# Order of the low and high halves where the second mixture of a fused attention and two-mixture kernel begins

## Chip, cores and metric

The kernel runs on one core of one Trainium2 chip. The metric is the time of one execution on the device, in microseconds (us). Less is better.

## What is computed

The reference is a chain of three stages, here without its shapes' bookkeeping:

```python
q_s = softmax(q, axis=-1); k_s = softmax(k, axis=2)          # 4 batches, 8 heads, 576 tokens, 64 wide
x = (q_s @ (k_s^T @ v)) laid out as 2304 x 512
x = (((x @ w1) * (x @ w2)) @ w3) @ w_out                      # first mixture, d_ff 1024
out = sum over e of p[:, e] * (relu(x @ w1[e]) @ w2[e])       # second mixture, 4 experts, d_ff 1024
```

All is in float32. The kernel makes each float32 product of three matmuls on fp32r operands: an operand is split in a high half (a copy rounded to fp32r) and a low half (the operand less its high half), and high x high, high x low and low x high are added up in PSUM.

## The kernel before

**Blocks and forms.** The 2304 tokens are three pairs of two blocks of 384 (`NPB` is 3, `TB` 384). A product of a weight block with one pair is made as a two-by-two block product in Winograd's form: seven products in place of eight. Each works on one of seven forms of the pair's activations: B11, B21, B22 (quarters of `whole[pb]`), and T1 to T4 (T1 and T3 are differences of quarters; T2 is a quarter less T1, T4 a quarter less T2). The seven forms of weights are A11, A12, A22 and S1 to S4. A form of activations is 128 x 768. It takes, for T1 to T4, a difference (`t_form`), then a high half on ACT (`form_hi`, L555), then a low half (`form_lo`, L888 on DVE, L399 on POOL). `t_form` is L878 on DVE and L407 on POOL. High half of a form done counts `f_hi`, low half `f_ready`; TensorE waits for `f_ready` before the first product that uses the form.

**Units.** The first mixture has `NM` = 24 units (weight block m, pair pb). The last six are (6,0), (7,0), (6,1), (7,1), (6,2), (7,2), units 18 to 23. Its result y goes back into `whole[pb]`: `mix_add(n)` (L958, eight additions out of PSUM) ends the pair's y at units 19, 21 and 23. The second mixture takes y as its input; `form_hi(3, ...)`, `form_hi(4, ...)` and `form_hi(5, ...)` (and likewise the other helpers) make the forms of y of pairs 0, 1 and 2. `y_for_form` is the wait for that: the old form's last product and the pair's last `mix_add`.

**Slots.** TensorE runs slot after slot. Slot n of the first mixture (`mix_slot` of TensorE) is: product A11 of unit n, products A22 and S4 of unit n-1, S2 and A12 of unit n, eight output tiles of unit n-1, S1 and S3 of unit n. One product is six matmuls of 384 columns, an output tile three. Slot 24 uses the first forms of pair 0 of y in the place of unit 24. The slots of the second mixture, e = 1 to 48 (slot 25 is e = 1), are A11(e), A22 and S4 of e-1, S2(e), six output tiles of the projection (`project`, 512 columns), A12, S1, S3. Pair 0's forms of y are used from slot 24 on (A22's T4 and S4's B22 in slot 25), pair 1's from slot 25, pair 2's from slot 26. S4 of unit n-1 waits for `c22_ready`, count n: `c22_part(n)` on DVE (L909) adds the snapshot `snap[:, 2]` (ACT, L558, after S3 of unit n-1 and so after slot n-1) to `Z_BANK` and writes `W_BANK`; S4 then writes on `Z_BANK`.

**DVE's slot.** `mix_slot(n)` on DVE is `mix_c22(n-1)` (which is `c22_part(n)`), `gate(n-1, 0)` (L926), `a_second(n-1)` (L949), `gate(n-1, 1)`, two `gate_lo` (L932), `mix_add(n-1)` and `a_first(n)` (L941). TensorE's output tiles 0 and 4 wait for the first and second `gate_lo`. In the second mixture `finish_c` holds `c22_part`, the three low halves of the relu (L977) and `c12_part` (L983), `begin_c` is `c11_part` (L989) and a relu low half, and `add_out` adds tiles of the projection to `acc` (L1015, L1017) and thereby frees their banks.

**ACT's slot.** `mix_begin(n)` is `snap_p7(n-1)`, `snap_p1(n)` and `gate_hi(n-1, 0)`; `mix_end(n)` is `snap_p6(n)` and `gate_hi(n-1, 1)`. `slot_begin` is the same for the second mixture, with the high halves of the relu (L609).

**Order.** The order of each engine is written out by hand: nothing is planned at build time. Each engine works strictly in its own order, so a step that waits holds all behind it. POOL makes the forms of weights too (`weight_sums`, `weight_form`, L379 and L381, and `u2_rows`). The load of the first `u2` on SP's queue waits for the weight form S4 of block 8.

Of the kernel before, what the change touches and what calls it, by code (L numbers as in the profile page):

```python
# [13 lines left out]
def attention_then_two_mixtures(nc, q, k, v, moe_w12, moe_w3t, moe_w_out, probs, exp_w1, exp_w2, out):  # L14
# [16 lines left out]
    NPB = NB // 2  # L31
    NM = KF * NPB
# [85 lines left out]
    with ExitStack() as ctx:  # L118
        def sem(name):
            return ctx.enter_context(nc.semaphore(name))  # L120
# [29 lines left out]
        t_raw = [[sem(f"t_raw{pb}_{i + 1}") for i in range(4)] for pb in range(NPB)]  # L150
# [18 lines left out]
        B11, B21, T1, T2, T3, T4, B22 = range(7)  # L169
# [61 lines left out]
        def y_for_form(engine, pb, form):  # L231
            engine.wait_ge(prod[USER[form]], LAST[pb] + 1)
            engine.wait_ge(mix_added, MIX_TILES * (LAST[pb] + 1 - NPB))

        def t_parts(pb, form):

            if form == T1:
                return quarter(pb, 1, 0), quarter(pb, 0, 0)
            if form == T2:
                return quarter(pb, 1, 1), xf_raw[pb][:, T1, LO]  # L240
            if form == T3:
                return quarter(pb, 1, 1), quarter(pb, 1, 0)
            return quarter(pb, 0, 1), xf_raw[pb][:, T2, LO]
# [88 lines left out]
        def _(pool):  # L332
# [37 lines left out]
            def weight_form(m, form):  # L370

                pool.wait_ge(u1_in, (m + 1) * 16)
                of = sums[:, SUM_OF[form]] if form in SUM_OF else WHOLE_OF[form]
                to = uf_of(m)
                if m == KF - 1:
                    pool.wait_ge(w_split, KF - 2)
                elif m:
                    pool.wait_ge(prod[form], users_of(m - 2 if m == KF else m - 1))
                nc.gpsimd.tensor_scalar(to[:, form, HI], of, 1.0, 0.0, ALU.mult, ALU.add).then_inc(pool_hi, 1)  # L379
                pool.wait_ge(pool_hi, m * 7 + MADE.index(form) + 1)  # L380
                nc.gpsimd.tensor_tensor(to[:, form, LO], of, to[:, form, HI].bitcast(F32), ALU.subtract).then_inc(form_ready[form], 1)  # L381
# [13 lines left out]
            def form_lo(u, form):  # L395

                pb = u % NPB
                pool.wait_ge(f_hi[pb][form], u // NPB + 1)
                nc.gpsimd.tensor_tensor(xf[pb][:, form, LO], of_form(pb, form), xf[pb][:, form, HI].bitcast(F32),  # L399
                                        ALU.subtract).then_inc(f_ready[pb][form], 1)  # L400

            def t_form(u, form):

                pb = u % NPB
                y_for_form(pool, pb, form)
                whole_, less = t_parts(pb, form)
                nc.gpsimd.tensor_tensor(xf_raw[pb][:, form, LO], whole_, less, ALU.subtract).then_inc(t_raw[pb][form - T1], 1)  # L407

# [56 lines left out]
            form_lo(3, B22)  # L465
            form_lo(4, B11)
            weight_form(KF, A11)
            weight_form(KF, S2)
            t_form(4, T3)
            weight_form(KF, A12)  # L470
            form_lo(4, B21)
            for form in (S1, S3, A22, S4):
                weight_form(KF, form)
            pool.wait_ge(mix_ready, MIX_TILES * NM)
            u2_rows(0)
            form_lo(4, B22)
            form_lo(5, B11)
            form_lo(5, B21)
            form_lo(5, B22)
            pool.wait_ge(u2_ready, 1)  # L480
# [8 lines left out]
        def _(act):  # L489
# [56 lines left out]
            def form_hi(u, form):  # L546

                pb = u % NPB
                if form not in PLACE:
                    act.wait_ge(t_raw[pb][form - T1], u // NPB + 1)  # L550
                elif u < NPB:
                    x_for_form(act, pb, form)
                else:
                    y_for_form(act, pb, form)
                nc.scalar.activation(xf[pb][:, form, HI], of_form(pb, form), ACT.Copy).then_inc(f_hi[pb][form], 1)  # L555
# [41 lines left out]
            def mix_begin(n):  # L597
                snap_p7(n - 1)
                snap_p1(n)
                gate_hi(n - 1, 0)  # L600
# [10 lines left out]
            def relu_c11(e):  # L611
                act.wait_ge(c11_ready, NM + e + 1)
                relu_hi(C11, 0, 0, Y_BANK)
# [140 lines left out]
            mix_end(NM - 3)  # L754
            form_hi(3, T1)
            form_hi(3, T2)
            form_hi(3, B21)
            mix_begin(NM - 2)
            form_hi(3, B22)
            mix_end(NM - 2)  # L760
            form_hi(3, T3)
            form_hi(3, T4)
            mix_begin(NM - 1)
            form_hi(4, B11)
            mix_end(NM - 1)
            form_hi(4, B21)
            form_hi(4, B22)
            mix_begin(NM)
            form_hi(4, T2)
            mix_end(NM)  # L770
            form_hi(4, T1)
            form_hi(4, T3)
            relu_c11(0)
            slot_begin(1, 1)
            form_hi(5, B11)
            form_hi(5, B21)
            form_hi(4, T4)
            form_hi(5, T1)
            form_hi(5, T2)
            relu_c11(1)  # L780
# [25 lines left out]
        def _(dve):  # L806
# [61 lines left out]
            def t_form(u, form):  # L868

                pb = u % NPB  # L870
                if u < NPB:
                    x_for_form(dve, pb, form)
                else:
                    y_for_form(dve, pb, form)
                if form in (T2, T4):
                    dve.wait_ge(t_raw[pb][0 if form == T2 else 1], u // NPB + 1)
                whole_, less = t_parts(pb, form)
                nc.vector.tensor_tensor(xf_raw[pb][:, form, LO], whole_, less, ALU.subtract).then_inc(t_raw[pb][form - T1], 1)  # L878

            def form_lo(u, form):  # L880

                pb = u % NPB
                if form == T1:
                    dve.wait_ge(t_raw[pb][1], u // NPB + 1)
                if form == T2:
                    dve.wait_ge(t_raw[pb][3], u // NPB + 1)
                dve.wait_ge(f_hi[pb][form], u // NPB + 1)
                nc.vector.tensor_tensor(xf[pb][:, form, LO], of_form(pb, form), xf[pb][:, form, HI].bitcast(F32),  # L888
                                        ALU.subtract).then_inc(f_ready[pb][form], 1)
# [15 lines left out]
            def c22_part(n):  # L905

                dve.wait_ge(snapped[2], n)
                dve.wait_ge(prod[S1], n)
                nc.vector.tensor_tensor(W_BANK[:, 0:TB], Z_BANK[:, 0:TB], snap[:, 2, :], ALU.add).then_inc(c22_ready, 1)  # L909

            def mix_c22(n):

                if n:
                    dve.wait_ge(g_lo, 2 * n)
                c22_part(n + 1)
# [41 lines left out]
                    to = whole[pb][:, t // KD, t % KD, :]  # L957
                    nc.vector.tensor_tensor(to, O_BANK[(MIX_TILES * n + t) % TT][:, 0:TB], to, ALU.add).then_inc(mix_added, 1)  # L958

            def mix_slot(n, ahead=True, added=False):  # L960

                if not added:
                    mix_c22(n - 1)
                gate(n - 1, 0)
                a_second(n - 1)
                gate(n - 1, 1)
                gate_lo(n - 1, 0)
                gate_lo(n - 1, 1)
                if n > NPB:
                    mix_add(n - 1)  # L970
                if ahead:
                    a_first(n)
# [15 lines left out]
                dve.wait_ge(prod[A12], n)  # L988
                nc.vector.tensor_tensor(Y_BANK[:, 0:TB], Y_BANK[:, 0:TB], snap[:, 0, :], ALU.add).then_inc(c11_ready, 1)  # L989

            def finish_c(e, par):

                n = e + NM
                c22_part(n)
                relu_lo(C22, 1, 1, W_BANK, e)
                relu_lo(C21, 1, 0, X_BANK[1 - par], e)
                dve.wait_ge(snapped[1], n)
                c12_part(n)
                relu_lo(C12, 0, 1, Z_BANK, e)

            def begin_c(e):

                c11_part(e + NM + 1)
                relu_lo(C11, 0, 0, Y_BANK, e + 1)
# [114 lines left out]
                    shares()  # L1119
            t_form(3, T1)  # L1120
            t_form(3, T2)
            mix_slot(NM - 3)
            t_form(3, T4)
            form_lo(3, T2)
            mix_slot(NM - 2)
            form_lo(3, T1)
            form_lo(3, T3)
            form_lo(3, T4)
            mix_slot(NM - 1)
            t_form(4, T1)  # L1130
            t_form(4, T2)
            mix_c22(NM - 1)
            t_form(4, T4)
            mix_slot(NM, ahead=False, added=True)
            nc.vector.memset(token[:, 0:1], 0.0).then_inc(acc_added, O0)
            form_lo(4, T2)
            begin_c(0)
            form_lo(4, T1)
            dve.wait_ge(pchain, 4)
            finish_c(1, 1)  # L1140
            t_form(5, T1)
            add_out(1, 0, 0, True, 0, 3)
            form_lo(4, T3)
            add_out(1, 0, 0, True, 3, 4)
            t_form(5, T2)
            add_out(1, 0, 0, True, 4, 5)
            t_form(5, T4)
            add_out(1, 0, 0, True, 5, 6)
            begin_c(1)
            form_lo(4, T4)  # L1150
            form_lo(5, T2)
            finish_c(2, 0)
            t_form(5, T3)
            add_out(2, 1, 0, True, 0, 2)
            form_lo(5, T1)
# [9 lines left out]
            with dve.Fori(1, NG // 2 - 1) as gp:  # L1165
                for s in range(1, 2 * NPB + 1):
                    e = gp * (2 * NPB) + s
# [3 lines left out]
            for s in range(1, 2 * NPB - 1):  # L1171
                e = NE - 2 * NPB + s
# [435 lines left out]
```

## Time and profile before

| | us |
|---|---|
| median of 3 runs (1130.61 to 1131.31) | 1130.66 |
| profiled execution: its own time | 1130.66 |
| profiled execution: span | 1128.1 |
| TensorE busy (matmul) | 1113.7 |
| DVE busy | 699.7 |
| ACT busy | 318.3 |
| POOL busy | 394.9 |

The span runs from the first to the last instruction that the profile holds; 2.6 us of the profiled execution's own time lie around it. TensorE's granted clock is 0.9 of full speed or more in all of the page's 40 slices. A busy matmul row overlaps the next one: a row of 384 columns lasts 0.33 us, and the next begins 0.17 us after it. So whether TensorE stands still is read from the starts of successive rows.

### The profile page before, as it was taken

What the parts mean: (1) busy time and instruction counts of PE and PEld (TensorE: products, weight loads), DVE (VectorE), ACT (ScalarE), POOL (GpSimd) and SP (SyncE); (2) the same over time, 40 slices, a digit from 0 to 9 for tenths busy, and PEclk for the clock granted to TensorE, in tenths of its full rate; (3) what the DMA queues carried; (4) which work ended last, traced back from release to release, by engine and by line L of the source; (5) the groups of instructions that cost most, each with busy time, mean ns of one, the idle gap of its engine ahead of it and who ended that gap; (6) DMA issues with size and microseconds to landing.
All of it is one profiled execution on the core that took longest, in us unless ns stands there. A gap on an engine that the chain in (4) does not pass through costs nothing.

```text
span 1128.1 us, 16828 instructions
## 1 busy us (share of the span) xinstructions
PE 1113.7 (99%) x6160; PEld 1020.3 (90%) x6160; DVE 699.7 (62%) x1085; ACT 318.3 (28%) x641; POOL 394.9 (35%) x509
## 2 busy tenths in 40 slices
PE   8999999999999899999999999999999999999998
PEld 7878999999999889889999889998899998899987
DVE  6779676676768875555555555555555555555555
ACT  5778621212124331112221122211122211222111
POOL 1580633334444743314223132341323423234210
PEclk9999999999999999999999999999999999999999
DMA  7840000000000101001000010010100101001012
GB/s 294 314 159 1 20 20 1 19 20 19 20 20 1 56 1 38 19 19 37 19 19 23 15 37 19 19 37 0 37 19 19 37 0 37 19 19 37 1 56 112
DMA packets 12605, 46.77 MB, mean 41 GB/s; under 512 B 1552, under 2 KB 1552, under 8 KB 11536
## 3 DMA queue, kind: packets, MB, share of 16 engines
q1 hardware_dynamic: 12560, 46.18, 11.7%
q8 instruction: 27, 0.44, 0.2%
q14 instruction: 18, 0.15, 0.0%
HBM read 41.46 MB, written 4.72 MB: 41 GB/s over the span
## 4 chain that ended last, share of the span: by engine, by line
PE 93%; DVE 3%; POOL 1%; issue 1%; ACT 1%; DMA 1%; SPq 0%; DVEq 0%; ACTq 0%
PE bank L1192 31%; PE bank L1194 30%; PE bank L1193 30%; PE bank L1236 1%; DVE whole L958 1%; PE bank L1262 1%; POOL qb L342 1%; DMA wout_raw<-in_moe_w_out 1%; PE bank L1249 1%; DVE qsum L845 0%; PE bank L1221 0%; DVE xf L888 0%; DVE xf_raw L878 0%; POOL qb L349 0%; DVE kneg L823 0%
## 5 line engine op out<-in xcount | busy, mean ns | idle before, releaser
L1192 PE MATMUL bank<-xf,uf 128*128 128x384 f32 x966 | 324.5, 336 | 3.9 <-DVE bank L909 2.1
L1194 PE MATMUL bank<-xf,uf 128*128 128x384 f32 x966 | 323.4, 335 | 0.0
L1193 PE MATMUL bank<-xf,uf 128*128 128x384 f32 x966 | 323.1, 334 | 0.0
L1017 DVE SCALAR_TENSOR_TENSOR acc<-bank,pg,acc 128x512 f32<-128x512 f32 x270 | 202.7, 751 | 168.9 <-PE bank L1194 168.9
L609 ACT ACTIVATE hT<-bank 128x384 fp32r<-128x384 f32 x192 | 93.9, 490 | 502.7 <-DVE bank L989 429.0
L1194 PE MATMUL bank<-u,hT 128*128 128x512 f32 x576 | 225.1, 391 | 0.0
L1193 PE MATMUL bank<-u,hT 128*128 128x512 f32 x576 | 224.9, 391 | 0.0
L1192 PE MATMUL bank<-u,hT 128*128 128x512 f32 x576 | 224.0, 389 | 0.0
L1192 PEld LDWEIGHTS bank<-xf,uf 128*128 128x128 f32 x966 | 181.4, 188 | 9.4 <-issue 5.9
L1193 PEld LDWEIGHTS bank<-xf,uf 128*128 128x128 f32 x966 | 181.4, 188 | 1.9
L1194 PEld LDWEIGHTS bank<-xf,uf 128*128 128x128 f32 x966 | 181.3, 188 | 0.0
L558 ACT ACTIVATE snap<-bank 128x384 f32<-128x384 f32 x216 | 106.1, 491 | 229.9 <-PE bank L1194 229.9
L977 DVE SCALAR_TENSOR_TENSOR hT<-bank,hT 128x384 fp32r<-128x384 f32 x192 | 106.9, 558 | 98.2 <-ACT hT L609 93.6
L379 POOL TENSOR_SCALAR uf<-stage 128x256 fp32r<-128x256 f32 x69 | 28.7, 416 | 389.1 <-PE bank L1194 389.0
L1194 PEld LDWEIGHTS bank<-u,hT 128*128 128x128 f32 x576 | 108.1, 188 | 22.6
L1193 PEld LDWEIGHTS bank<-u,hT 128*128 128x128 f32 x576 | 108.1, 188 | 21.6
L1192 PEld LDWEIGHTS bank<-u,hT 128*128 128x128 f32 x576 | 108.2, 188 | 21.4
L958 DVE TENSOR_TENSOR whole<-bank,whole 128x384 f32<-128x384 f32 x168 | 87.1, 556 | 3.9 <-PE bank L1194 3.9
L909 DVE TENSOR_TENSOR bank<-bank,snap 128x384 f32<-128x384 f32 x72 | 40.7, 565 | 69.6 <-ACT snap L558 68.3
L381 POOL TENSOR_TENSOR uf<-sums,uf 128x256 fp32r<-128x256 f32 x92 | 68.1, 740 | 7.7
L379 POOL TENSOR_SCALAR uf<-sums 128x256 fp32r<-128x256 f32 x92 | 39.7, 431 | 54.8 <-PE bank L1194 54.7
L1194 PE MATMUL bank<-g,wf 128*128 128x384 f32 x168 | 56.4, 335 | 0.0
(106 smaller groups left out, 1188.2 us busy)
## 6 DMA issues: line engine op xcount, KB each, us to landing
stage<-in_exp_w SPq DMA_DIRECT2D x16, 512.0 KB, 3.3
u_raw<-in_exp_w SPq DMA_DIRECT2D x15, 512.0 KB, 3.3
kT<-in_k SPq DMA_DIRECT2D x4, 1152.0 KB, 8.6
qb<-in_q SPq DMA_DIRECT2D x6, 768.0 KB, 7.2
out<-acc SPq DMA_DIRECT2D x18, 256.0 KB, 2.0
vb<-in_v SPq DMA_DIRECT2D x4, 1024.0 KB, 5.8
stage<-in_moe_w SPq DMA_DIRECT2D x8, 512.0 KB, 3.3
stage<-in_moe_w3t SPq DMA_DIRECT2D x4, 512.0 KB, 3.4
```

Source lines behind the costliest of these rows:

```text
L342: nc.gpsimd.tensor_tensor(raw, raw, qmax[i % 2][:].unsqueeze(2).broadcast_to((P, TT * H, D)), ALU.subtract).then_inc(q_shifted, 1)
L379: nc.gpsimd.tensor_scalar(to[:, form, HI], of, 1.0, 0.0, ALU.mult, ALU.add).then_inc(pool_hi, 1)
L381: nc.gpsimd.tensor_tensor(to[:, form, LO], of, to[:, form, HI].bitcast(F32), ALU.subtract).then_inc(form_ready[form], 1)
L558: nc.scalar.activation(snap[:, i, :], ps[:, 0:TB], ACT.Copy).then_inc(snapped[i], 1)
L609: nc.scalar.activation(hT[:, HI, j, th, :], ps[:, 0:TB], ACT.Relu).then_inc(hi_done[blk], 1)
L909: nc.vector.tensor_tensor(W_BANK[:, 0:TB], Z_BANK[:, 0:TB], snap[:, 2, :], ALU.add).then_inc(c22_ready, 1)
L958: nc.vector.tensor_tensor(to, O_BANK[(MIX_TILES * n + t) % TT][:, 0:TB], to, ALU.add).then_inc(mix_added, 1)
L977: nc.vector.scalar_tensor_tensor(hT[:, LO, j, th, :], ps[:, 0:TB], 0.0, hT[:, HI, j, th, :].bitcast(F32), ALU.max, ALU.subtract).then_inc( ...
L1017: nc.vector.scalar_tensor_tensor(acc[:, tile, :], O_BANK[t % TT], scale, acc[:, tile, :], ALU.mult, ALU.add).then_inc(acc_added, 1)
L1192: nc.tensor.matmul(ps, w_hi_, x_hi_, start=start, stop=False, skip_group_check=onto)
L1193: nc.tensor.matmul(ps, w_hi_, x_lo_, start=False, stop=False, skip_group_check=onto)
L1194: return nc.tensor.matmul(ps, w_lo_, x_hi_, start=False, stop=stop, skip_group_check=onto)
```

## The change

DVE's `mix_slot` is split in `mix_c22` and `mix_rest`, so that forms can stand between or around them, and `finish_c` can leave out its `c22_part`. The orders of POOL, ACT and DVE from slot 21 to slot 26 are changed. The `t_form` of T4 of the last pair goes from DVE to POOL, with a wait for T2's difference. Nothing is added to or taken from what is computed, and TensorE's order and SP's stay as they are.

```diff
@@ POOL
                 y_for_form(pool, pb, form)
+                if form == T4:
+                    pool.wait_ge(t_raw[pb][1], u // NPB + 1)
@@ POOL's order
             form_lo(4, B11)
             weight_form(KF, A11)
+            t_form(4, T3)
             weight_form(KF, S2)
-            t_form(4, T3)
+            form_lo(4, B21)
             weight_form(KF, A12)
-            form_lo(4, B21)
             for form in (S1, S3, A22, S4):
                 weight_form(KF, form)
             pool.wait_ge(mix_ready, MIX_TILES * NM)
             u2_rows(0)
             form_lo(4, B22)
             form_lo(5, B11)
+            t_form(5, T4)
             form_lo(5, B21)
             form_lo(5, B22)
@@ ACT's order
             mix_end(NM - 3)
             form_hi(3, T1)
             form_hi(3, T2)
+            form_hi(3, T3)
+            form_hi(3, T4)
             form_hi(3, B21)
             mix_begin(NM - 2)
             form_hi(3, B22)
             mix_end(NM - 2)
-            form_hi(3, T3)
-            form_hi(3, T4)
+            form_hi(4, B11)
             mix_begin(NM - 1)
-            form_hi(4, B11)
+            form_hi(4, B21)
             mix_end(NM - 1)
-            form_hi(4, B21)
+            form_hi(4, T1)
+            form_hi(4, T2)
+            mix_begin(NM)
             form_hi(4, B22)
-            mix_begin(NM)
-            form_hi(4, T2)
             mix_end(NM)
-            form_hi(4, T1)
             form_hi(4, T3)
+            form_hi(4, T4)
             relu_c11(0)
             slot_begin(1, 1)
             form_hi(5, B11)
             form_hi(5, B21)
-            form_hi(4, T4)
             form_hi(5, T1)
@@ DVE
-            def mix_slot(n, ahead=True, added=False):
-                if not added:
-                    mix_c22(n - 1)
+            def mix_slot(n):
+                mix_c22(n - 1)
+                mix_rest(n)
+            def mix_rest(n, ahead=True):
                 gate(n - 1, 0)
...
-            def finish_c(e, par):
+            def finish_c(e, par, added=False):
                 n = e + NM
-                c22_part(n)
+                if not added:
+                    c22_part(n)
@@ DVE's order
             t_form(3, T1)
             t_form(3, T2)
-            mix_slot(NM - 3)
+            mix_c22(NM - 4)
             t_form(3, T4)
+            mix_rest(NM - 3)
             form_lo(3, T2)
-            mix_slot(NM - 2)
             form_lo(3, T1)
+            mix_c22(NM - 3)
             form_lo(3, T3)
+            mix_rest(NM - 2)
             form_lo(3, T4)
-            mix_slot(NM - 1)
             t_form(4, T1)
+            mix_c22(NM - 2)
             t_form(4, T2)
+            mix_rest(NM - 1)
+            t_form(4, T4)
+            form_lo(4, T2)
             mix_c22(NM - 1)
-            t_form(4, T4)
-            mix_slot(NM, ahead=False, added=True)
+            form_lo(4, T1)
+            mix_rest(NM, ahead=False)
             nc.vector.memset(token[:, 0:1], 0.0).then_inc(acc_added, O0)
-            form_lo(4, T2)
             begin_c(0)
-            form_lo(4, T1)
             dve.wait_ge(pchain, 4)
             finish_c(1, 1)
+            add_out(1, 0, 0, True, 0, 1)
+            form_lo(4, T3)
+            add_out(1, 0, 0, True, 1, 2)
             t_form(5, T1)
-            add_out(1, 0, 0, True, 0, 3)
-            form_lo(4, T3)
+            add_out(1, 0, 0, True, 2, 3)
+            form_lo(4, T4)
             add_out(1, 0, 0, True, 3, 4)
             t_form(5, T2)
             add_out(1, 0, 0, True, 4, 5)
-            t_form(5, T4)
+            begin_c(1)
             add_out(1, 0, 0, True, 5, 6)
-            begin_c(1)
-            form_lo(4, T4)
+            c22_part(NM + 2)
             form_lo(5, T2)
-            finish_c(2, 0)
+            finish_c(2, 0, added=True)
             t_form(5, T3)
```

## Rows read from the trace of the kernel before

**Rows 1.** The page: busy time of each engine over the span.
```profile
PE 1113.7 (99%) x6160; PEld 1020.3 (90%) x6160; DVE 699.7 (62%) x1085; ACT 318.3 (28%) x641; POOL 394.9 (35%) x509
```
**Rows 2.** Waits of TensorE over the whole span: total us, times, longest us.
```profile
PE bank L1192 <- DVE bank L909: 3.4, 2, 2.1
```
**Rows 3.** Timeline of TensorE, slots 21 to 26: start, duration, idle before in brackets.
```profile
334.23 0.33 PE L1192 MATMUL bank<-xf,uf_last 128*128 128x384 f32 x1
...
345.69 0.33 PE L1192 MATMUL bank<-xf,uf 128*128 128x384 f32 x1
...
352.27 0.34 PE L1194 MATMUL bank<-g,wf_last 128*128 128x384 f32 x1
352.64 0.45 PE L1192 MATMUL bank<-g,wf_last 128*128 128x384 f32 x1
...
359.34 0.34 PE L1194 MATMUL bank<-xf,uf 128*128 128x384 f32 x1
359.71 0.44 PE L1192 MATMUL bank<-xf,uf 128*128 128x384 f32 x1
...
371.15 0.34 PE L1194 MATMUL bank<-xf,uf_last 128*128 128x384 f32 x1
372.81 0.44 PE L1192 MATMUL bank<-xf,uf_last 128*128 128x384 f32 x1 [1.33 <-DVE bank L909]
...
384.59 0.34 PE L1194 MATMUL bank<-xf,uf 128*128 128x384 f32 x1
387.00 0.41 PE L1192 MATMUL bank<-xf,uf 128*128 128x384 f32 x1 [2.07 <-DVE bank L909]
...
402.45 0.34 PE L1194 MATMUL bank<-xf,uf 128*128 128x384 f32 x1
402.91 0.41 PE L1192 MATMUL bank<-xf,uf 128*128 128x384 f32 x1
```
**Rows 4.** Timeline of DVE, slots 21 to 25.
```profile
335.24 0.56 DVE L909 TENSOR_TENSOR bank<-bank,snap 128x384 f32<-128x384 f32 x1
...
344.28 0.55 DVE L941 TENSOR_TENSOR a_sb<-bank,snap 128x384 f32<-128x384 f32 x1
...
352.02 4.08 DVE L958 TENSOR_TENSOR whole<-bank,whole 128x384 f32<-128x384 f32 x8 [0.52 <-PE bank L1194]
...
356.49 2.69 DVE L888 TENSOR_TENSOR xf<-xf_raw,xf 128x768 fp32r<-128x768 f32 x3
...
369.89 2.39 DVE L878 TENSOR_TENSOR xf_raw<-whole,xf_raw 128x768 f32<-128x768 f32 x1
372.20 0.55 DVE L909 TENSOR_TENSOR bank<-bank,snap 128x384 f32<-128x384 f32 x1
...
383.69 2.69 DVE L888 TENSOR_TENSOR xf<-xf_raw,xf 128x768 fp32r<-128x768 f32 x1
386.30 0.55 DVE L909 TENSOR_TENSOR bank<-bank,snap 128x384 f32<-128x384 f32 x1
...
392.12 0.75 DVE L1015 TENSOR_SCALAR acc<-bank,pg 128x512 f32<-128x512 f32 x1 [0.52 <-PE bank L1194]
393.48 0.75 DVE L1015 TENSOR_SCALAR acc<-bank,pg 128x512 f32<-128x512 f32 x1 [0.61 <-PE bank L1194]
```
**Rows 5.** Timeline of ACT: high halves in slot 21, snapshot in slot 25.
```profile
339.34 1.58 ACT L555 ACTIVATE xf<-xf_raw 128x768 fp32r<-128x768 f32 x2
...
383.07 0.49 ACT L558 ACTIVATE snap<-bank 128x384 f32<-128x384 f32 x1
```
**Rows 6.** Timeline of POOL: T3's difference in slot 21, a low half in slot 23.
```profile
340.34 1.87 POOL L407 TENSOR_TENSOR xf_raw<-whole 128x768 f32<-128x768 f32 x1
...
368.90 2.56 POOL L399 TENSOR_TENSOR xf<-whole,xf 128x768 fp32r<-128x768 f32 x1
```
**Rows 7.** Timelines of POOL and DVE near 122 us.
```profile
122.01 1.46 POOL L360 TENSOR_TENSOR sums<-stage 128x256 f32<-128x256 f32 x1
...
122.80 1.49 DVE L888 TENSOR_TENSOR xf<-xf_raw,xf 128x768 fp32r<-128x768 f32 x1
```

## The prediction

> **What bounds the kernel now.** I read the page first: TensorE is busy for 1113.7 us [rows 1] of a span of 1128.1, so only what keeps TensorE standing can be won. Then TensorE's waits: one line stands out, two waits on DVE's L909, `c22_part`, 3.4 us in all [rows 2]. Then TensorE's timeline, by the starts of rows. The pitch of a 384-column row is 0.17 us. An unhindered slot takes 345.69 - 334.23 = 11.46 us for 66 matmuls, so a product takes 1.04 and S4 is due 2.08 after its slot begins [rows 3]. Gaps beyond the pitch: 1.66 - 0.17 = 1.49 us before S4 in slot 24, 2.24 before S4 in slot 25, 0.29 before S4 in slot 26, 0.20 before S4 in slot 23 and 0.20 at an output tile in slot 22 [rows 3]. The first row behind each lasts 0.41 to 0.45 in place of 0.33 [rows 3], about 0.1 more each. Sum 4.4 + 0.5 = 4.9 us. Some 0.3 at the output tiles of slot 24, too thinly spread for a row of its own, makes 5.2. That is the ceiling: 0.46%. Outside slots 22 to 27 the change touches nothing.
>
> DVE's timeline says why S4 waits. A form pass of 768 columns lasts 0.95 and three in a row 2.69, a pitch of 0.87. In slot 25 `c22_part` runs at 386.30, behind a pass that took 2.69 by itself; in slot 24 at 372.20, behind one that took 2.39 [rows 4]. Those long ones are the point. POOL's low half at 368.90 took 2.56 [rows 6]; POOL's difference of the same size, with DVE on PSUM, took 1.87 [rows 6]. POOL was held about 0.7 us until DVE's earlier pass ended; then DVE's pass issued at 369.89 stood until POOL ended at 371.46, and took 0.82 from there to 372.28 [rows 4, 6]. So a DVE pass with both inputs in SBUF and a POOL pass shut each other out, whole pass by whole pass. And when both queues are full they take turns: POOL's pass of 122.01 ends at 123.47, and DVE's, issued back to back at 122.80, ends at 124.29, 0.82 later; it did not go ahead of the waiting POOL [rows 7].
>
> The Trainium skill (SBUF — State Buffer, section on the two separate sides) says that such a DVE operation and a GpSimd operation take one port pair exclusively, for the whole instruction. The trace agrees. Were the passes only slowed in proportion, the collisions below would cost less than half and the time would come out near the second rival's.
>
> **The change, part by part.** I follow the engines from slot 21, whose beginning is unchanged, with the durations above.
>
> *Slot 21.* T4's difference of pair 0 goes between `c22_part` at 335.24 [rows 4] and the first gate. The gate must wait for A22, two products after 334.23, so to 336.3 and some latency; a pass begun at 335.71 lets it begin at 336.58. Hidden, cost 0. If it were not, at most 0.87 on the gate, and `gate_lo` has the rest of the slot.
>
> *Boundary 21 to 22.* DVE ends `a_first` with the next start at 344.75 [rows 4] and now does the low halves of T2 and T1 ahead of `c22_part`, where before it did one difference and one low half with POOL idle. But ACT's order moves POOL's B21 into this stretch. T1's and T2's high halves end at 340.92 [rows 5] (pitch 0.74); T3's must wait for POOL's difference, 340.34 + 1.87 = 342.21 [rows 6], and is followed by T4's and then B21's: 342.3 + 0.74 + 0.74 + 0.84 = 344.6. POOL's low half of B21 so starts at 344.7, at the same moment as DVE's T2. Whoever wins, they take turns: if DVE wins, T2 ends at 345.7, POOL at 347.4, T1 at 348.2; if POOL wins, it ends at 346.5, T2 at 347.35, T1 at 348.2. `c22_part` ends at 348.7, S4 starts at 348.8. It was due at 345.69 + 2.08 = 347.77. Cost 1.0 + 0.1 = 1.1 us. Bounds: 0 if T1 follows T2 at once (`c22_part` ends 347.05), 1.9 if a whole POOL pass also lies ahead of the second one. I take 1.1, the turns of [rows 7]. Behind `c22_part` stands T3's low half (0.87) and then the gate: gate at 349.5, its high half 350.1, `gate_lo` 351.2 to 351.8, TensorE's output tiles due at 352.0. Hidden by 0.2. The slot ends 0.9 later than before (1.1, less the old 0.3, which I take as hidden, plus rounding); if the old 0.3 stays, because something else made it, 1.2.
>
> *Boundary 22 to 23.* The additions of slot 22 (eight in 4.08 [rows 4]) end the y of pair 1. ACT at once makes B11's high half, 0.84, which used to come after the next slot's gate; POOL's low half wants to start 0.9 after the last addition. DVE is then in T4's low half, and T1's difference of pair 1 stands behind it, both ahead of `c22_part`. T4's low half ends 1.3 after the additions, POOL's pass takes 1.7 from there, T1's 0.82, `c22_part` 0.5. In clock times, with the lag of 0.85: additions end 352.02 + 4.08 + 0.85 = 356.95 [rows 4], POOL issued 357.9, free 358.3 to 360.0, T1 to 360.8, `c22_part` to 361.3, against S4 due at 358.3 + 2.08 = 360.4. Cost 1.0 + 0.1. Bounds again 0 and 1.9. Then T2's difference and the gate follow; with POOL's weight forms taking turns (0.7 a pass) `gate_lo` is late by 0 to 0.3: I take 0.1. Old cost here 0.3, so the lag grows by 0.9 to 1.8 at slot 24's start (371.1 against 369.2).
>
> *Boundary 23 to 24.* Before: 1.6 at S4 and 0.3 at the output tiles, with four passes and POOL's low half of B21 in between. Now T4's difference and T2's low half precede `c22_part`; POOL is in small weight forms. DVE is ready 370.3, two passes and two turns of up to 0.7 bring `c22_part` to an end at 372.7 to 373.6, S4 due 373.2. I take 0.3 in all, with T1's low half, now ahead of the gate, in it. The lag is 1.8 - 1.9 + 0.3 = +0.2 at slot 25.
>
> *Slot 25.* Ahead of `c22_part` there is no form pass any more, only `c11_part` and a relu low half. The snapshot it waits for comes at 383.07 to 383.56 [rows 5]; DVE is free by then, `c22_part` ends near 384.2, due 385.0. The whole 2.24 + 0.1 goes: -2.3.
>
> *Slot 26.* `c22_part` is ahead of T2's low half: -0.4. T3's and T4's low halves and T1's and T2's differences stand between single tiles of `add_out`. A tile comes every 1.36 us (393.48 - 392.12) and costs DVE 0.75, leaving 0.5 to 0.6 [rows 4], while a pass takes 0.87, plus up to 1.85 if POOL's low half of B11 is ahead. Three banks cover this: a tile's bank is wanted 2.7 us after the tile is done. By my count the closest is 0.5 us. Cost 0, and if the cover goes, some 0.5.
>
> *The moved T4 on POOL.* 1.85 on POOL in place of 0.95 on DVE, waiting for T2's difference, by my count at 395.9 (it stands behind four tiles of `add_out`). Queued behind it: the low halves of B21 and B22 of pair 2, then all weight forms of the next weight block. B22's low half waits for ACT anyway (after T3's high half, after DVE's `finish_c`), which I count to 406.7 (both counts are estimates from the pitches above), so POOL has 7 us to spare. Cost 0.
>
> *Other moved steps.* POOL's T3 and B21 ahead of the weight forms S2 and A12: 1.85 later each, needed by TensorE five and more us on. SP's `u2` load waits for the weight form S4, which ends earlier than before, as B11's low half is earlier. Cost 0.
>
> **Sum**: against the profiled execution's 1130.66 (which is also the median): +0.9 (slot 22) +0.9 (slot 23) -1.6 (slot 24) -2.3 -0.4 = **-2.5 us: 1128.2**.
>
> **Rivals.** *Full gain, no collision before S4.* DVE keeps its back-to-back passes together, or ACT and POOL come late enough. Then only 0.3 of slot 24 is left of 5.2: 1125.8. For: in slot 22 the two starts are a tie. Against: either winner gives the same end. Chance 0.15.
>
> *One collision of two.* Either POOL's B21 or B11 misses DVE's stretch: 1.1 less: 1127.1. Chance 0.20.
>
> *Collisions as forecast but dearer*: gates or output tiles late too, or the old 0.3 stays, each 0.3 to 1: 1129.3. Chance 0.17.
>
> *Slower: POOL's passes are ahead of nearly every DVE pass at the three boundaries.* Place: the five POOL passes of forms in slots 21 to 24. Price: 1.85 + 0.1 each, 9.7 in all, less the slack of 0.7 before S4 in each of three slots, 7.6. Less the 5.2 won: +2.4: 1133.1. It decides once four of the five lie ahead of S4 or a gate (two leave a gain, as in my forecast). Against: between them they would have to wait for DVE's stretch, and during the additions, on PSUM, POOL is free to work off its queue. Chance 0.04.
>
> *The change does not do what it says*: in slots 22 and 23 `c22_part` is not ahead of the low halves but behind two passes. That is in the forecast; it is why less than the ceiling comes.
>
> **Numbers.** Forecast 0.44, its own range 1127.7 to 1128.8. Range for 8 in 10: 1125.8 to 1129.8. The bound of a measurable difference is 0.2%, 2.3 us: 1128.4. The first two rivals and over half of the forecast lie below it: faster 0.61, within 0.2% 0.35, slower 0.04.
>
> **What would show it.** In the profile after: TensorE's gaps at S4 of slots 25 and 26 gone, slot 24's at 0.3 or less, and two new gaps near 1.1 in slots 22 and 23, each with L909 as releaser; there a DVE L888 and an L878 of 1.8 to 2.8 us beside a POOL L399. If the two gaps are missing, the turns are wrong. If slots 25 or 26 still stand, the step on `finish_c` is. If slot 27 begins late, POOL's queue behind T4 is.

## The result and the profile after

The changed kernel takes 1127.43 us (median of 7 runs, 1127.08 to 1127.51), the kernel before 1130.64 (7 runs beside it, 1129.97 to 1131.69). The ratio is 0.997, with a 95% interval of 0.996 to 0.9979: faster by 3.2 us, 0.3%. The forecast was 1128.2 with a range of 1125.8 to 1129.8, and 0.61 for faster.

The page of the changed kernel: TensorE is busy for 1113.3 us, 0.4 less than before [rows 1], in a span that is 2.6 us shorter, 1125.5. Of the profiled execution's own time, 1127.51, 2.0 us lie around the span, where it was 2.6 before. Waits of TensorE in slots 21 to 26 (engine and line waited for; total us, times, longest):

```profile
PE bank L1203 <- DVE bank L912: 1.6, 2, 0.8
```

Still two waits on `c22_part`, here L912, but 1.6 us in place of 3.4 [rows 2], and they are not the same two. TensorE's timeline (start, duration; in brackets idle before), for S4 of slots 22 and 23:

```profile
347.69 0.34 PE L1205 MATMUL bank<-xf,uf_last 128*128 128x384 f32 x1
348.78 0.45 PE L1203 MATMUL bank<-xf,uf_last 128*128 128x384 f32 x1 [0.75 <-DVE bank L912]
...
360.19 0.34 PE L1205 MATMUL bank<-xf,uf 128*128 128x384 f32 x1
361.35 0.45 PE L1203 MATMUL bank<-xf,uf 128*128 128x384 f32 x1 [0.81 <-DVE bank L912]
```

and for S4 of slots 24, 25 and 26, where the pitch is now whole (0.17):

```profile
373.02 0.34 PE L1205 MATMUL bank<-xf,uf_last 128*128 128x384 f32 x1
373.19 0.34 PE L1203 MATMUL bank<-xf,uf_last 128*128 128x384 f32 x1
...
384.75 0.33 PE L1205 MATMUL bank<-xf,uf 128*128 128x384 f32 x1
384.92 0.33 PE L1203 MATMUL bank<-xf,uf 128*128 128x384 f32 x1
...
400.25 0.33 PE L1205 MATMUL bank<-xf,uf 128*128 128x384 f32 x1
400.43 0.33 PE L1203 MATMUL bank<-xf,uf 128*128 128x384 f32 x1
```

The starts of A11 give the length of each slot, which is how the rest of this text compares kernels (the beginning of an execution varies by some tenths and is left out so). Each such row is one profiled execution. The changed kernel's whole time, in all that follows, is the median above:

| slot | before | after | forecast of the difference | measured |
|---|---|---|---|---|
| 21 | 11.46 | 11.46 | 0 | 0 |
| 22 | 11.74 | 12.50 | +0.9 | +0.76 |
| 23 | 11.81 | 12.82 | +0.9 | +1.01 |
| 24 | 13.38 | 11.73 | -1.6 | -1.65 |
| 25 | 17.88 | 15.51 | -2.3 | -2.37 |
| 26 | 15.97 | 15.54 | -0.4 | -0.43 |
| sum | 82.24 | 79.56 | -2.5 | -2.68 |

Why slots 22 and 23 wait stands in the timelines of DVE and POOL. DVE:

```profile
344.84 3.40 DVE L891 TENSOR_TENSOR xf<-xf_raw,xf 128x768 fp32r<-128x768 f32 x2
348.17 0.55 DVE L912 TENSOR_TENSOR bank<-bank,snap 128x384 f32<-128x384 f32 x1
...
357.34 0.95 DVE L891 TENSOR_TENSOR xf<-xf_raw,xf 128x768 fp32r<-128x768 f32 x1
358.21 2.60 DVE L881 TENSOR_TENSOR xf_raw<-whole 128x768 f32<-128x768 f32 x1
360.74 0.55 DVE L912 TENSOR_TENSOR bank<-bank,snap 128x384 f32<-128x384 f32 x1
```

POOL:

```profile
344.73 1.83 POOL L399 TENSOR_TENSOR xf<-whole,xf 128x768 fp32r<-128x768 f32 x1 [2.42 <-ACT xf L558]
...
357.98 2.02 POOL L399 TENSOR_TENSOR xf<-whole,xf 128x768 fp32r<-128x768 f32 x1 [4.75 <-ACT xf L558]
```

In slot 22 POOL's low half of B21 came 0.1 us ahead of DVE's first pass and ran in its usual time; the two DVE passes together took 3.40 where 1.82 is usual. In slot 23 DVE's pass of 357.34 was first, POOL's of 357.98 had to wait for its end, and then DVE's of 358.21 waited for POOL's, which ended at 360.00, and ended itself 0.81 later: DVE's pass was next in its own queue and still did not go ahead of the waiting POOL.

### The profile page after: what moved, and what is told of

It reads as the page before. It is cut to its first block, busy times and chain, and to the rows that moved or that the text cites. A ratio compares the mean times of both kernels' runs of the same rounds, so it can differ in the third digit from the quotient of the medians.

```text
span 1125.5 us, 16828 instructions
## 1 busy us (share of the span) xinstructions
PE 1113.3 (99%) x6160; PEld 1020.3 (91%) x6160; DVE 700.1 (62%) x1084; ACT 318.5 (28%) x641; POOL 395.7 (35%) x510
## 4 chain that ended last, share of the span: by engine, by line
PE 95%; DVE 3%; POOL 1%; ACT 0%; issue 0%; DMA 0%; SPq 0%; DVEq 0%; ACTq 0%
PE bank L1203 31%; PE bank L1205 31%; PE bank L1204 31%; PE bank L1247 1%; PE bank L1273 1%; POOL qb L342 1%; PE bank L1260 1%; DVE qsum L848 0%; DMA wout_raw<-in_moe_w_out 0%; PE bank L1232 0%; DVE whole L961 0%; DVE xf L891 0%; POOL qb L349 0%; DVE kneg L826 0%; DVE w3t_lo L812 0%
## 5 line engine op out<-in xcount | busy, mean ns | idle before, releaser
L912 DVE TENSOR_TENSOR bank<-bank,snap 128x384 f32<-128x384 f32 x72 | 40.7, 566 | 70.4 <-ACT snap L561 69.0
```

## The experiments

**1. Hold POOL in slot 22.**

```diff
             t_form(3, T3)
+            pool.wait_ge(c22_ready, NM - 2)
             form_lo(3, B21)
```

> The changed kernel with one wait more: POOL starts the low half of B21 of pair 0 only when c22_part of slot 22 is done. Theory (POOL and DVE passes shut each other out and take turns): DVE's two low halves in front of c22_part take 0.95 each in place of 3.40 for both, S4 of slot 22 has no gap (it had 0.9), TensorE's slots 23 to 27 begin 1.1 us earlier, time 1127.4 - 1.1 = 1126.3. Rival (the long DVE passes come of something else than POOL, or the gap of c22_part standing behind two passes at all): the gap stays, 1127.4, or worse by what POOL is late.

Measured: 1126.48 us (1126.39 to 1126.71). Slot 22 takes 11.45 in place of 12.50; slot 23 keeps its gap of 0.98. DVE, the stretch of slot 22:

```profile
344.61 1.82 DVE L892 TENSOR_TENSOR xf<-xf_raw,xf 128x768 fp32r<-128x768 f32 x2
346.34 0.56 DVE L913 TENSOR_TENSOR bank<-bank,snap 128x384 f32<-128x384 f32 x1
346.81 0.95 DVE L892 TENSOR_TENSOR xf<-xf_raw,xf 128x768 fp32r<-128x768 f32 x1
```

and POOL:

```profile
346.98 2.49 POOL L399 TENSOR_TENSOR xf<-whole,xf 128x768 fp32r<-128x768 f32 x1 [4.92 <-DVE bank L913]
```

The two DVE passes still stand in front of `c22_part`, and it is in time: so the gap is not the passes' own. An added wait made the kernel faster by 0.95, with nothing taken out. Now POOL is the one that stands (2.49 in place of 1.85), and nobody needs it soon.

**2. Hold POOL in slot 23.** The same wait, `pool.wait_ge(c22_ready, NM - 1)`, ahead of `form_lo(4, B11)`.

> The changed kernel with one wait more: POOL starts the low half of B11 of pair 1 only when c22_part of slot 23 is done. Theory: T1's difference takes 0.95 in place of 2.60, S4's gap of 1.0 in slot 23 goes, -1.1; POOL's weight forms start about 1 us later against TensorE, which may add up to 0.3 in slot 24: 1126.3 to 1126.7. Rival (something else makes that pass long): 1127.4 or more.

Measured: 1125.86 us (1125.71 to 1126.45). Slot 23 takes 11.47 in place of 12.82 and slot 24 11.56 in place of 11.73: 1.5 us, more than the 0.7 to 1.1 expected. DVE's two differences of pair 1, around `c22_part`:

```profile
358.08 0.95 DVE L882 TENSOR_TENSOR xf_raw<-whole 128x768 f32<-128x768 f32 x1
...
359.42 0.95 DVE L882 TENSOR_TENSOR xf_raw<-whole,xf_raw 128x768 f32<-128x768 f32 x1
```

They took 2.60 and 1.50. With the pass in front of `c22_part` free, the one behind it, in front of the gate, is too, and the 0.26 at the output tiles goes; slot 24's 0.25 at its tiles shrinks as well.

**3. Clear slot 22 by order alone.**

```diff
             form_hi(3, T2)
+            form_hi(3, B21)
             form_hi(3, T3)
             form_hi(3, T4)
-            form_hi(3, B21)
```

> The changed kernel with ACT's high half of B21 of pair 0 back in front of T3's and T4's; no wait added. Theory: POOL's low half of B21 runs at once behind its difference of T3, near 342.3, while DVE adds from PSUM, so nothing collides: the gap of slot 22 goes, 1126.3, the same as with the wait. Rival (a wait on POOL helps by delaying POOL as a whole, not by clearing this one stretch): 1127.4.

Measured: 1126.61 us (1126.47 to 1126.86). Slot 22 takes 11.46. POOL's low half of B21 ran from 342.48 to 344.33, under DVE's additions from PSUM; DVE's passes took 1.82. So it is this one coincidence, made by the change's own move of B21's high half behind T3's and T4's, and not POOL's general lateness.

**4. Both waits.**

> The changed kernel with both waits: POOL's low halves of B21 of pair 0 and of B11 of pair 1 each start behind c22_part of their slot. Theory: the two gaps are separate collisions, so the gains of the single runs add: 0.95 and 1.5 us by the trace, 1127.4 - 2.45 = 1125.0. Rival (what POOL is made late by in slot 22 comes back in slot 23 or 24): 1125.9, no better than the wait in slot 23 alone.

Measured: 1124.74 us (1124.56 to 1125.02), ratio to the kernel before 0.9948 (0.9935 to 0.9962). Slots 21 to 26 take 77.01 in place of 79.56: the gains add up (2.55 against 1.0 + 1.5). TensorE waits for nothing over 0.3 us in this stretch; the windows of slots 22 and 23 (us; busy us of TensorE, its weight loads, DVE, ACT, POOL; granted clock; DMA):

```profile
345.70:357.20 11.50, 11.50 (x68) 11.50 (x67) 10.42 (x19) 3.93 (x7) 4.32 (x2) 1.00 0.01 2
357.20:368.60 11.40, 11.40 (x67) 11.40 (x66) 10.32 (x18) 4.55 (x8) 9.77 (x10) 1.00 0.00 1
```

**5. A version with more.** The order of run 3, the wait of run 2, the low half of T1 of pair 1 behind `finish_c(1, 1)`, and `form_hi(5, B22)` ahead of `form_hi(5, T3)`.

> The changed kernel with four edits: ACT's high half of B21 of pair 0 ahead of T3's (no collision in slot 22), the wait of POOL on c22_part of slot 23, the low half of T1 of pair 1 moved behind finish_c of slot 25, and ACT's high half of B22 of the last pair ahead of T3's. Theory: -1.0 and -1.5 as measured singly; the third takes 0.2 off the gate of slot 24, the fourth the 0.15 by which POOL's first weight form is late in slot 27: 1124.6. Rival (the third puts a pass more among the tiles of add_out and a bank comes late, as with the move of T1 alone in the kernel before): a gap of 0.5 to 0.9 in slot 25's projection, 1125.3.

Measured: 1124.81 us (1124.72 to 1125.06), the same as with the two waits. The rival's gap did not come, but slot 24 keeps 0.1 and slot 27 0.2. No gap longer than that is left in these slots.

**6. T1's low half alone, in the kernel before.**

```diff
             begin_c(0)
-            form_lo(4, T1)
             dve.wait_ge(pchain, 4)
             finish_c(1, 1)
+            form_lo(4, T1)
             t_form(5, T1)
```

> The kernel before with one step moved: DVE's low half of T1 of pair 1 from ahead of c22_part of slot 25 to behind finish_c. Theory: the gap of 2.24 at S4 of slot 25 goes whole (-2.3), but one pass more stands among the tiles of add_out, with POOL's low half of B11 of pair 2 beside it, so begin_c and c22_part of slot 26 come later and the gap of 0.3 there grows to about 1.2: in sum -1.4, 1129.2. Rival (slot 25's gap has more than this pass behind it, so that this alone gives little): above 1130. Third (the tiles of add_out hide the pass): -2.3, 1128.3.

Measured: 1129.25 us (1128.9 to 1130.36), the number that was expected, but the profile does not show the expected way. In it slots 21 to 26 take 81.74 against 82.24, only 0.5 less. The gap at S4 of slot 25 is gone, but one of 0.7 stands in front of A22: T2's low half, still ahead of `c11_part`, took 1.71 beside POOL's pass over `u2`. Slot 26's gap stayed at 0.3. And a bank came late, in TensorE's timeline:

```profile
383.26 0.34 PE L1194 MATMUL bank<-xf,uf 128*128 128x384 f32 x1
384.14 0.44 PE L1192 MATMUL bank<-xf,uf 128*128 128x384 f32 x1 [0.54 <-ACT snap L558]
...
391.28 0.39 PE L1194 MATMUL bank<-u,hT 128*128 128x512 f32 x1
392.40 0.50 PE L1192 MATMUL bank<-u,hT 128*128 128x512 f32 x1 [0.73 <-DVE acc L1015]
```

T1's difference (2.61, held by POOL's low half of B11) stood in front of the first tile of `add_out`. In this execution the one moved pass gives back most of what it wins. But the profiled execution (1129.85) is one of the four longest of ten, 1129.85 to 1130.36; the other six take 1128.9 to 1129.29. What differs in those no profile shows; T2's low half starting just ahead of POOL's pass, as in the profile before, would fit. The change also moves T2's low half two steps up and puts a tile in front of each pass.

**7. T4's difference of the last pair back on DVE.**

```diff
@@ POOL
             form_lo(5, B11)
-            t_form(5, T4)
             form_lo(5, B21)
@@ DVE
             add_out(1, 0, 0, True, 4, 5)
+            t_form(5, T4)
             begin_c(1)
```

> The changed kernel with T4's difference of the last pair back on DVE, behind the fifth tile of add_out in slot 25. Theory (the move to POOL costs and gains nothing): DVE has some 0.8 us to spare before c22_part of slot 26, the pass takes 0.95 and no POOL pass is beside it: 0 to +0.3, 1127.4 to 1127.7. Rival (the move to POOL is what takes away the gap of slot 26): +0.5 or more, with a gap at S4 or at the first projection tile of slot 26.

Measured: 1128.55 us (1128.33 to 1129.01), 1.1 slower than the changed kernel: outside what was expected, and on the rival's side, but the gap is elsewhere. Slot 25 takes 16.22 in place of 15.51, with a gap in front of its sixth projection tile:

```profile
393.29 0.39 PE L1205 MATMUL bank<-u,hT 128*128 128x512 f32 x1
394.08 0.50 PE L1203 MATMUL bank<-u,hT 128*128 128x512 f32 x1 [0.41 <-DVE acc L1020]
```

POOL no longer waits for T2's difference, so its low half of B21 follows that of B11 at once, and DVE's difference of T1, 391.43, took 1.94.

**8. The same, with POOL held.** `pool.wait_ge(t_raw[2][1], 2)` ahead of POOL's `form_lo(5, B21)`.

> The changed kernel with T4's difference of the last pair on DVE again, as in the run before, but POOL still waits for T2's difference of that pair before its low half of B21. Theory (what the move to POOL brought is this hold: without it POOL's low half of B21 runs at 390 to 392.5 beside DVE's difference of T1, and the bank of tile 4 comes late): the gap of 0.55 among the tiles of slot 25 goes, at most 0.1 stays at S4 of slot 26: 1127.4 to 1127.6. Rival (DVE's pass more costs it): 1128.5, the gap stays.

Measured: 1128.67 us (1128.21 to 1129.31). The gap among the tiles went (slot 25 takes 15.51 again), as expected, but the time did not. The collision moved on; DVE's timeline:

```profile
395.88 0.74 DVE L1021 TENSOR_SCALAR acc<-bank,pg 128x512 f32<-128x512 f32 x1
396.54 2.15 DVE L881 TENSOR_TENSOR xf_raw<-whole,xf_raw 128x768 f32<-128x768 f32 x1
398.61 0.55 DVE L994 TENSOR_TENSOR bank<-bank,snap 128x384 f32<-128x384 f32 x1
```

and POOL's:

```profile
396.03 1.84 POOL L399 TENSOR_TENSOR xf<-whole,xf 128x768 fp32r<-128x768 f32 x1 [5.48 <-DVE xf_raw L881]
```

T2's difference releases POOL's low half of B21 just ahead of DVE's T4, which takes 2.15; slot 26 takes 16.56 in place of 15.54, with gaps of 0.64 in front of A22 and 0.23 in front of S4. With T4 on POOL the two passes are one behind the other on the same engine and cannot collide. By slots 21 to 26 of these two profiles (80.45 and 80.64 against 79.56) that is worth 0.9 to 1.1 us in the changed order.

**9. T4 on POOL alone, in the kernel before.**

> The kernel before with only T4's difference of the last pair moved to POOL (with its wait for T2's). Theory: in that order three tiles of add_out come ahead of any pass that POOL's B21 could hold up, so there is no gap to take away in slot 25; the low half of B21 now ends near 400.5 and holds T4's low half on DVE a little: the gap of 0.3 in slot 26 stays, 0 in sum, slots 21 to 27 take 82.2 us as before. Rival (the move relieves DVE ahead of c22_part of slot 26): that gap goes, 81.8 us, and 0.4 less time.

Measured: 1130.98 us (1129.33 to 1131.62), ratio 0.9997 (0.9987 to 1.0007). Slot 26 takes 15.78 in place of 15.97, its gap at S4 0.17 in place of 0.29: between theory and rival. But slot 25 takes 19.44 in place of 17.88, and that is the clock. Windows of this execution (us; busy us by engine; granted clock in the third column from the end):

```profile
387.50:388.00 0.50, 0.50 (x5) 0.50 (x4) 0.50 (x2) 0.23 (x1) 0.50 (x1) 1.00 1.00 377
388.00:388.50 0.50, 0.50 (x4) 0.50 (x3) 0.50 (x2) 0.00 (x0) 0.03 (x1) 0.62 0.37 148
388.50:390.00 1.50, 1.50 (x7) 1.50 (x6) 0.94 (x3) 0.49 (x1) 0.00 (x0) 0.50 0.00 0
...
391.00:391.50 0.50, 0.50 (x3) 0.40 (x2) 0.00 (x0) 0.50 (x2) 0.00 (x0) 0.50 0.00 0
391.50:392.00 0.50, 0.50 (x3) 0.41 (x3) 0.00 (x0) 0.50 (x1) 0.50 (x1) 0.97 0.00 0
```

From 388.1 to 391.5 TensorE runs at 0.50, its lower level of 1.2 GHz, having stood 2.06 us before S4 at 386.96. The matmul pitch there is 0.32 in place of 0.17; the loss is 1.6 us. The times of this kernel lie in two groups, 1129.33 to 1129.93 (four) and 1130.98 to 1131.62 (six, the profiled one among them), and the mean granted clock of each execution divides them in the same way: 0.998 in all six, 0.999 or 1.0 in all four. So it does for the kernel before: of its 64 executions beside these runs, 22 have 0.998, and they take 1131.41 to 1132.31; the others have 0.999 or 1.0 and take 1129.86 to 1130.96, but for one of 1131.48. The ratio of 0.9997 compares two mixtures of groups. Group by group, against the 19 executions taken beside it, this kernel is faster: medians 1129.86 against 1130.29, and 1131.21 against 1131.80.

**10. The gap by itself, in the changed kernel.**

```diff
             dve.wait_ge(pchain, 4)
+            dve.wait_ge(f_ready[1][B22], 2)
             finish_c(1, 1)
```

> The changed kernel with one wait on DVE: c22_part of slot 25 waits until POOL has made the low half of B22 of pair 1, near 386.4, so S4 of slot 25 has a gap of 2.1 us again, as in the kernel before, and no pass is added. The profile of the run with T4 alone on POOL showed the granted clock at 0.50 from 388.1 to 391.5 right behind such a gap. Theory (the gap lets the clock fall in some executions, and costs 1.6 more in those): times in two groups 1.3 to 1.7 apart, near 1129.6 and 1131.2; median 2.2 to 3.8 above the changed kernel's. Rival (the fall has to do with other things of those executions, not with the gap): one group at 1129.6, within 0.5.

Measured: 1131.24 us (1129.43 to 1131.75): four runs at 1129.43 to 1129.91, seven at 1131.22 to 1131.75. The profiled one is of the upper group (1131.29). TensorE's timeline and windows:

```profile
384.50 0.34 PE L1206 MATMUL bank<-xf,uf 128*128 128x384 f32 x1
386.88 0.41 PE L1204 MATMUL bank<-xf,uf 128*128 128x384 f32 x1 [2.04 <-DVE bank L912]
...
387.68 0.52 PE L1205 MATMUL bank<-xf,uf 128*128 128x384 f32 x1
```

```profile
388.00:389.00 1.00, 1.00 (x5) 1.00 (x5) 0.68 (x2) 0.00 (x0) 0.00 (x0) 0.50 0.00 0
```

The gap costs 2.2 us by itself, and in seven of eleven executions 1.6 more, because the clock falls behind it. Their mean granted clock is 0.998, that of the four others 1.0. No pass was added; only the gap was put back.

**11. The kernel before, profiled twice more.**

> The kernel before once more, for a second profile. Its times scatter over 2.4 us (1129.9 to 1132.3), those of the changed kernel over 0.4. Theory (several starts of POOL and DVE passes are near ties, and the winner differs from execution to execution): a different row between slots 22 and 26, with a gap longer or shorter by 0.3 to 1.8, and the span differs by as much. Rival (the scatter lies at the beginning, in loads from memory, or around the span): slots 21 to 27 take 93.7 us again to 0.1.

Measured: 1129.88 us, slots 21 to 26 82.26, the same slots within 0.06 us, the clock at 1.00 from slot 21 to 27. The theory of near ties finds nothing here.

> The kernel before once more. Its times lie in two groups, 1129.9 to 1130.9 and 1131.3 to 1132.3. Theory: if this profile's execution is of the upper group, the granted clock falls to 0.5 for some 3.4 us right behind the gap of slot 25, and slots 21 to 27 take 83.9 us; if it is of the lower, the clock stays at 1.0 and they take 82.3. Rival: an execution of the upper group with the clock at 1.0 there.

Measured: 1130.82 us, between the groups, with the clock at 1.00. Slot 25 takes 17.51 in place of 17.88, and its gap is split, 0.73 in front of A22 and 1.09 in front of S4:

```profile
384.92 0.45 PE L1192 MATMUL bank<-xf,uf 128*128 128x384 f32 x1 [0.56 <-ACT snap L558]
...
387.16 0.41 PE L1192 MATMUL bank<-xf,uf 128*128 128x384 f32 x1 [0.93 <-DVE bank L909]
```

T2's low half of pair 1 took 1.73 in place of 0.95, because POOL's first pass over `u2` was 0.13 us ahead of it. So near ties do decide some executions, if for little. An execution of the upper group was not caught in a profile of this very kernel, so where its clock falls is not seen, only that its mean is lower (run 9).

## Why the prediction was right, and where not

**What bounds, and the ceiling.** Right. 5.2 us were put as the most to be won; with both waits 5.2 went from slots 21 to 26 (82.24 to 77.01).

**The boundaries 21 to 22 and 22 to 23.** Right, in place and size: 0.91 + 0.13 in slot 22 and 0.98 + 0.13 + 0.26 in slot 23, where 1.1 and 1.1 + 0.1 stood. That the gaps come of POOL's passes is shown by taking the pass out of the stretch, by a wait in each slot and in slot 22 by order alone (runs 1, 2, 3), each time to the full effect. That the two engines take turns when both queue is read from slot 23's timeline. The tie in slot 22 fell to POOL, with the end forecast (S4 at 348.8). The old 0.3 at slot 22's output tile did not come back, as was assumed. The sentence on the Trainium skill (SBUF — State Buffer, section on the two separate sides) holds: whole passes, not slowed ones (DVE's pass of 358.21 ends 0.81 after POOL's).

**Slots 24, 25, 26.** Right to 0.1 us each. The gap of slot 25 went whole because nothing but `c11_part` and a relu low half is left in front of `c22_part`. Run 6 shows that taking out one of the two passes does not always do it: the other can hold `c11_part`, and with it A22.

**The tiles of `add_out` and T4 on POOL.** Both were put at 0. In the slots the tiles' cost is 0, and T4 on POOL in the kernel before takes 0.2 off slot 26 (run 9). POOL does have the time: T4's difference starts at 395.92 and B22's low half at 406.71, where 395.9 and 406.7 were counted. But that was the only reason given for T4. Runs 7 and 8 show that the move is needed: with T4 on DVE the new order would lose 0.9 to 1.1, by one collision or another, and the cover of 0.5 us at the banks, named as the closest, is the one that gives way.

**The median.** Here the sum missed a term: -2.5 against -3.2, and 1127.43 lies below the forecast's own range of 1127.7 to 1128.8, inside the wide one. The slots give -2.68, so their terms are 0.2 off in all. The other 0.5 lies outside the span. Of the two profiled executions' own times (1130.66 and 1127.51, 3.15 apart) the spans explain 2.6; what lies around the span went from 2.6 to 2.0. The prediction put that at nothing, without a reason ("Outside slots 22 to 27 the change touches nothing"). One thing goes with it: by medians, 2.5 to 2.6 us lie around the span in the kernel before and in runs 6 and 7, and 2.0 to 2.2 in the changed kernel and in all other edited runs, and these are the ones in which POOL has the wait for T2's difference of the last pair. Runs 7 and 8 differ in that wait alone, 2.5 and 2.2; run 9 adds it, with T4, to the kernel before, and its two groups are 0.4 and 0.6 faster. Why it moves the time around the span is open.

The clock is not the missing term. The median of the kernel before, 1130.64, is within 0.02 us of the profiled execution, whose clock never fell, and at most two of its seven executions (1131.31 and 1131.69) can be of the upper group. It counts where the share of that group is larger: the kernel before had medians of 1130.25 to 1131.59 beside the later runs. None of the 61 executions of the changed kernel and runs 1 to 8, whose slots have no gap of 2 us, has a mean clock under 0.999.

**The rivals.** None came. The number alone would not say so: 1127.43 is nearer to the 1127.1 of one collision of two, which is also what merely slowed passes would give, than to 1128.2. The slots decide: both collisions are there, at 0.9 and 1.0. The median stands beside a rival's figure because of the 0.5 around the span; without it, it would be 1127.9, in the forecast's own range. The full gain (1125.8) was to be had, and more, with two waits (run 4: 1124.7).

## What to carry to other kernels

Where two engines shut each other out pass by pass, the place of a pass on the other engine belongs to a hand-written order as much as the passes on one's own: two waits that hold passes with time to spare out of the stretch in front of the critical step made this kernel 2.7 us faster, almost as much as the whole reordering. Take apart what a moved step does for the step behind it in its queue: T4 paid on POOL because its wait kept POOL's next low half away from T1's difference (run 7), and because, on POOL's own queue, it cannot collide with that low half (run 8). A gap of TensorE of 2 us can cost more than its length. And compare the time around the span too: here it moved by 0.5 us, which no wait in the profile shows.

## What the runs showed of the hardware that was not expected

Behind a stand of 2.0 us of TensorE (2.2 by the starts of rows) the granted clock fell from 1.00 to 0.50 (2.4 to 1.2 GHz) for about 3.4 us, beginning 0.7 to 1.2 us after work went on, in the two profiled executions of the upper groups (runs 9 and 10). 3.4 us at half the clock lower the mean over a span of 1128 us by 0.0015. A mean of 0.998, in place of 0.999 or 1.0, is found in 6 of 10 executions of run 9, 7 of 11 of run 10 and 22 of 64 of the kernel before, and these are the longest of each but for one of the kernel before. In the profiles before and of run 11's first, with the same gap, it did not. Behind gaps of 0.9 to 1.5 us no profile shows it. Between the medians of the two groups lie 1.4 us in run 9, 1.6 in run 10 and 1.5 in the kernel before.
